# The second layer's first product as seven block products per quad, on operands summed and split beforehand

**Profile.** One profiled execution on the slowest core, in us unless ns is written; L12 is line 12 of the kernel. 1 busy time (PEld: TensorE's weight loads), 2 busy tenths in 40 slices (PEclk: granted clock), 3 DMA queues, 4 the chain that ended last, 5 costly groups with the idle time before them and its releaser, 6 DMA issues.

```text
span 835.8 us, 12624 instructions
## 1 busy us (share of the span) xinstructions
PE 828.7 (99%) x5134; PEld 808.4 (97%) x5134; DVE 416.5 (50%) x464; ACT 374.5 (45%) x555; POOL 312.4 (37%) x295
## 2 busy tenths in 40 slices
PE   8999999999999999999999999999999999999998
PEld 8689999999999999999999999999999999999998
DVE  4966666542234587768666100000012488778763
ACT  4966765554445444444345421221133435353432
POOL 6867687664555600000000674574455400000000
PEclk9999999999999999999999999999999999999999
DMA  8946686474556895454533354665565986744853
GB/s 198 211 105 229 206 255 187 151 238 150 197 176 212 297 379 222 159 219 151 223 129 101 131 204 168 216 225 197 175 203 186 363 315 217 220 191 173 251 124 76
DMA packets 128521, 167.81 MB, mean 201 GB/s; under 512 B 56656, under 2 KB 116432, under 8 KB 123856
## 3 DMA queue, kind: packets, MB, share of 16 engines
q1 hardware_dynamic: 82360, 156.08, 54.8%
q10 hardware_dynamic: 46104, 10.92, 6.1%
HBM read 96.21 MB, written 70.78 MB: 200 GB/s over the span
## 4 chain that ended last, share of the span: by engine, by line
PE 93%; DMA 2%; SPq 2%; POOL 1%; ACTq 1%; issue 0%; ACT 0%; DVE 0%; DVEq 0%; POOLq 0%
PE ps L1287 48%; PE ps L1305 41%; DMA v_raw<-in_v_dram 2%; PE ps L1234 1%; SPq L444 1%; PE ps L1190 1%; PE ps L1215 1%; ACTq L864 1%; POOL v_raw L561 1%; PE ps L1164 0%; SPq L439 0%; PE ps L1328 0%; POOL v_raw L564 0%; POOL W L631 0%; SPq L448 0%
## 5 line engine op out<-in xcount | busy, mean ns | idle before, releaser
L1287 PE MATMUL ps<-xs,W 128*128 128x384 f32 x2304 | 407.9, 336 | 0.5 <-POOL W L631 0.5
L1287 PEld LDWEIGHTS ps<-xs,W 128*128 128x128 f32 x2304 | 398.5, 188 | 5.5 <-issue 3.9
L1305 PE MATMUL ps<-xs,Tm 128*128 128x384 f32 x1968 | 341.4, 334 | 0.0
L1305 PEld LDWEIGHTS ps<-xs,Tm 128*128 128x128 f32 x1968 | 341.1, 188 | 0.0
L807 ACT ACTIVATE xs<-ops 128x768 fp32r<-128x768 f32 (+1 forms) x148 | 111.7, 826 | 165.7 <-PE ps L1305 165.7
L643 POOL TENSOR_TENSOR ops<-ops 128x384 f32<-128x384 f32 x48 | 59.3, 1235 | 331.8 <-ACT ops L839 250.6
L1035 DVE TENSOR_TENSOR xs<-X,xs 128x768 fp32r<-128x768 f32 x38 | 44.0, 1184 | 193.7 <-ACT xs L807 193.7
L1035 DVE TENSOR_TENSOR xs<-ops,xs 128x768 fp32r<-128x768 f32 (+1 forms) x148 | 130.3, 942 | 0.0
L839 ACT ACTIVATE ops<-ps 128x768 f32<-128x768 f32 x48 | 39.1, 815 | 143.3 <-PE ps L1287 143.3
L1080 DVE SCALAR_TENSOR_TENSOR ops<-ps,t_a 128x768 f32<-128x768 f32 x48 | 45.9, 956 | 99.9 <-ACT t_a L831 98.2
L829 ACT ACTIVATE t_a<-ps 128x768 f32<-128x768 f32 x48 | 39.1, 814 | 93.3 <-PE ps L1287 93.3
(11 more groups left out here) (87 smaller groups left out, 470.6 us busy)
## 6 DMA issues: line engine op xcount, KB each, us to landing
gops<-ops SPq DMA_DIRECT2D x48, 1344.0 KB, 5.8
ops<-gops SPq DMA_DIRECT2D x36, 1536.0 KB, 6.5
X<-gops SPq DMA_DIRECT2D x22, 384.0 KB, 6.4
w_raw<-in_moe_w_in_dram SPq DMA_DIRECT2D x16, 512.0 KB, 4.2
t_raw<-in_moe_w_out_dram SPq DMA_DIRECT2D x6, 1024.0 KB, 11.4
out_dram<-y_out ACTq DMA_DIRECT2D x88, 48.0 KB, 2.2
k_raw<-in_k_dram SPq DMA_DIRECT2D x8, 288.0 KB
q_raw<-in_q_dram SPq DMA_DIRECT2D x16, 144.0 KB, 6.3
```

The lines of the kernel that those rows point to most:

```text
L1287: last = mm(banks[:, tb, :], W[:, slot, part, c, f * P:(f + 1) * P], x[:, x_part, at:at + TB], start=c == 0 and s == 0, stop=c == KC - 1 a ...
L1305: last = mm(banks[:, d, :], Tm[:, t, part, j, d * P:(d + 1) * P], g[:, g_part, at * TB:(at + 1) * TB], start=at == 0 and s == 0, stop=at = ...
```

**Old kernel.**

- time before, median of 3: 837.37 us
- time of the profiled execution: 838.02 us
- its span: 835.8 us
- PE busy: 828.7 us (99%)
- DVE busy: 416.5 us (50%)
- ACT busy: 374.5 us (45%)
- POOL busy: 312.4 us (37%)
- first products (L1287), both layers: 2304 matmuls, 407.9 us busy
- second products (L1305), without the last step: 1968 matmuls, 341.4 us busy
- granted clock of PE: 9 of 9 tenths in every slice

**Task.**

```python
def _attn_ref(q, k, v):                       # q, k, v: (4, 8, 576, 64)
    k_p = k.reshape(B, H, Sp, 8, D).mean(axis=3)
    v_p = v.reshape(B, H, Sp, 8, D).mean(axis=3)
    scores = (1.0 / np.sqrt(D)) * np.matmul(q, k_p.transpose(0, 1, 3, 2))
    attn = np.exp(scores - np.max(scores, axis=-1, keepdims=True))
    attn = attn / (np.sum(attn, axis=-1, keepdims=True) + 1e-09)
    return np.matmul(attn, v_p)

def _moe_ref(x, w_in, w_out):                 # (2304, 512), (512, 2048), (2048, 512)
    h = x @ w_in
    g = np.where(h >= 1, h, np.where(h <= -1, 0.0, (h + 1) ** 2 / 4.0))
    return g @ w_out

def _moe2_ref(x, w_in, w_out):                # the same sizes
    h = x @ w_in
    g = np.maximum(h, 0.0) + np.log1p(np.exp(-np.abs(h)))   # softplus
    return g @ w_out

def reference(...):
    x = attention output as (2304, 512)
    return _moe2_ref(_moe_ref(x))
```

**Change tried.** In layer two a quad (256 columns of the weights and a tile of 768 tokens, each halved, and 512 inputs, halved) is computed as seven products of blocks of 128 columns, 384 tokens and 256 inputs, where it was eight. Four sums of blocks of x (T1 to T4) per tile and four of w (WS1 to WS4) per slot are made by GpSimd; ScalarE and VectorE split all seven operands of x and of w. All 21 split operands of x are held on chip through the stage, so the buffers are laid out anew (the cells of tile 2 lie where X was, those of tile 1 in the fill buffers), and the quads run slot by slot, through the tiles there and back. Products P1 + P6 and others that share terms are joined by a copy from bank to bank before further accumulation (`seed`), copies out of PSUM (`copy_u2`, `copy_u3`), and additions (`add_h22`, `add_h12`); then softplus is taken of each quarter block by itself. X is read back for the second product after quad 22 is done. The second product of layer two goes through the tiles from the last to the first, and its first step is woven into the last quad. Layer one keeps its matmuls; its slot order, its buffers' places and the way in which attention writes X differ.

```diff
+A12, A11, A22, WS1, WS3, WS2, WS4 = range(PRODUCTS)
+W_GROUPS = ((A12, A22), (A22, WS1), (WS1, PRODUCTS))
+B11, B12, B21, B22, T1, T2, T3, T4 = "b11", "b12", "b21", "b22", "t1", "t2", "t3", "t4"
+BLOCK_OF = {B11: (1, 1), B12: (0, 1), B21: (1, 0), B22: (0, 0)}
+FINAL_P = {B22: 1, B11: 4, B12: 5, B21: 6}
+SPLITS = ((0, B22), (0, B11), (0, T1), (0, T3), (0, B21), (0, T4), (0, T2),
+          (1, B11), (1, T1), (1, T4), (1, T2), (2, T1), (1, B21), (1, T3), (1, B22),
+          (2, B11), (2, T4), (2, T2), (2, T3), (2, B21), (2, B22))
+SPLIT_AT = {x: n + 1 for n, x in enumerate(SPLITS)}
+SUMS = ((0, T1), (0, T3), (0, T2), (0, T4), (1, T1), (1, T2), (1, T4), (2, T1), (2, T2), (1, T3), (2, T3), (2, T4))
+SUM_AT = {x: n + 1 for n, x in enumerate(SUMS)}
+SNAKE = tuple((j, i) for j in range(JJ) for i in (range(NT) if j % 2 == 0 else range(NT - 1, -1, -1)))
...
+        CELLS = {(0, B22): ("spare", 0), (0, B11): ("z", 0), (0, T1): ("z", 1), (0, T3): ("z", 2), (0, T2): ("z", 3),
+                 (0, T4): ("z", 4), (0, B21): ("z", 5),
+                 (1, B11): ("xs0", 0), (1, T1): ("xs0", 1), (1, T4): ("xs0", 2), (1, T2): ("xs0", 3),
+                 (1, B21): ("xs1", 0), (1, T3): ("xs1", 1), (1, B22): ("xs1", 2), (2, T3): ("xs1", 3),
+                 (2, T1): ("X", 0), (2, T2): ("X", 1), (2, T4): ("X", 2), (2, B11): ("X", 3),
+                 (2, B22): ("X", 4), (2, B21): ("X", 5)}
+        Xo, Xo_sum = {}, {}
+        for (i, op), (region, n) in CELLS.items():
+            offset = at_of[region] + n * CELL
+            Xo[i, op] = place(f"Xo{i}_{op}", [P, 2, 2, TB], F32R, offset)
+            if op in (T1, T2, T3, T4):
+                Xo_sum[i, op] = place(f"Xo_sum{i}_{op}", [P, 2, TB], F32, offset + CELL // 2)
...
+            def load_second_weights(j):
+
+                if j < 2:
                     sp.wait_ge(t_added, 4)
-                sp.dma_start(w_raw[:, n % 2, :, :], win_src[layer][slot]).then_inc(w_loaded[n % 2], 16)
+                else:
+                    sp.wait_ge(wo_lo, len(W_GROUPS) * (j - 1))
+                sp.dma_start(w_raw[:, j % 2, :, :], win_src[1][j]).then_inc(wo_loaded[j % 2], 16)
...
+            def load_tile_first(i, last):
+
+                stored = range(JJ - 2) if not last else (JJ - 2,)
+                for j in stored:
+                    u = use_of(1, SNAKE.index((j, i)))
+                    sp.wait_ge(ops_stored[slot_of(u)], 16 * stores_until(u))
+                sp.wait_ge(*quads_done(SNAKE.index((JJ - 1, NT - 1)) + 1))
+                rows = slice(stored[0], stored[-1] + 1)
+                sp.dma_start(x_flat(i)[:, rows, :], gops[1][0, i, :, rows, :]
+                             ).then_inc((tile_last if last else tile_first)[i], 16)
...
+            for m in range(NT + 1, STEPS):
+                load_ops(0, m)
+                if m == NT + SLOTS - 1:
+                    load_raw(0, 2)
+                if m in (STEPS - 4, STEPS - 3):
+                    load_second_weights(m - STEPS + 4)
+            for q in range(QUADS):
+                if q % NT == 0 and q // NT + 2 < JJ:
+                    load_second_weights(q // NT + 2)
+                if q == QUADS - 4:
+                    load_b11(1)
+                if q == QUADS - 3:
+                    load_tile_first(2, False)
+                    for i in (1, 0):
+                        load_tile_first(i, False)
+                        load_tile_first(i, True)
+                    load_tile_first(2, True)
+                store_ops(1, q)
+                if q == QUADS - 2:
+                    load_raw(1, 0)
+                    load_ops(1, NT)
+            load_raw(1, 1)
+            for m in range(NT + 1, STEPS):
+                load_ops(1, m)
+                if m == NT + SLOTS - 1:
+                    load_raw(1, 2)
...
+            def block_sum(i, op):
+
+                if (i, op) in ((0, T1), (0, T3)):
+                    pool.wait_ge(t_lo, 2 * PRODUCTS)
+                if (i, op) in ((0, T2), (0, T4)):
+                    pool.wait_ge(t_lo, 2 * PRODUCTS)
+                    pool.wait_ge(step_done, 6 * NT)
+                if i == 1:
+                    pool.wait_ge(step_done, STEPS - 1 if op != T3 else STEPS)
+                if (i, op) in ((2, T1), (2, T2)):
+                    pool.wait_ge(split_lo, SPLIT_AT[0, T2])
+                if (i, op) == (2, T3):
+                    pool.wait_ge(step_done, STEPS)
+                if (i, op) == (2, T4):
+                    pool.wait_ge(split_lo, SPLIT_AT[1, B22])
+                pool.wait_ge(*x_final(i, B21 if op == T4 else B12))
+                if op == T2:
+                    pool.wait_ge(sum_made, SUM_AT[i, T1])
+                elif op == T4:
+                    pool.wait_ge(sum_made, SUM_AT[i, T2])
+                one, two = {T1: (x_raw(i, B12), x_raw(i, B11)), T3: (x_raw(i, B22), x_raw(i, B12)),
+                            T2: (x_raw(i, B22), Xo_sum.get((i, T1))), T4: (x_raw(i, B21), Xo_sum.get((i, T2)))}[op]
+                nc.gpsimd.tensor_tensor(Xo_sum[i, op][:, :, :], one[:, :, :], two[:, :, :], ALU.subtract
+                                        ).then_inc(sum_made, 1)
+
+            def weight_sums(j):
+
+                raw, s = w_raw[:, j % 2, :, :], Wo_sum[j % 2]
+                a11, a12, a21, a22 = (raw[:, c:c + 2, f * P:(f + 1) * P] for f in range(2) for c in (2, 0))
+                at = {x: s[:, x - WS1, :, :] for x in (WS1, WS3, WS2, WS4)}
+                pool.wait_ge(wo_loaded[j % 2], 16 * (j // 2 + 1))
+                if j == 0:
+                    pool.wait_ge(step_done, 5 * NT)
+                elif j == 1:
+                    pool.wait_ge(step_done, STEPS)
+                else:
+                    pool.wait_ge(*quads_done(NT * (j - 1)))
+                nc.gpsimd.tensor_tensor(at[WS1], a21, a22, ALU.add).then_inc(wo_added, 1)
+                nc.gpsimd.tensor_tensor(at[WS3], a11, a21, ALU.subtract).then_inc(wo_added, 1)
+                pool.wait_ge(wo_added, 4 * j + 1)
+                nc.gpsimd.tensor_tensor(at[WS2], at[WS1], a11, ALU.subtract).then_inc(wo_added, 1)
+                pool.wait_ge(wo_added, 4 * j + 3)
+                nc.gpsimd.tensor_tensor(at[WS4], a12, at[WS2], ALU.subtract).then_inc(wo_added, 1)
+
+            for k in range(QUADS):
+                if 2 * k < SHARED:
+                    shared_values(2 * k)
+                    shared_values(2 * k + 1)
+                    shared_keys(2 * k + 1)
+                s_sums(0, k)
+            weight_sums(0)
+            for i, op in SUMS:
+                block_sum(i, op)
+                if (i, op) == (2, T3):
+                    weight_sums(1)
+            for q in range(QUADS):
+                s_sums(1, q)
+                if q % NT == NT - 1 and (q + 1) // NT + 1 < JJ:
+                    weight_sums((q + 1) // NT + 1)
...
+            def seed(q):
+
+                act.wait_ge(p1_done, q + 1)
+                if q < 2:
+                    act.wait_ge(y_added, y_count(0, STEPS - 3))
+                nc.scalar.activation(bank_b(q), bank_a(q), ACT.Copy).then_inc(seeded, 1)
+
+            def copy_u2(q):
+
+                act.wait_ge(p6_done, q + 1)
+                wait(act, h12_made, q - 1)
+                nc.scalar.activation(u2[q % 2][:, :], bank_b(q), ACT.Copy).then_inc(u2_copied, 1)
+
+            def softplus(q, name, source, done):
+
+                act.wait_ge(done, q + 1)
+                act.wait_ge(*slot_free(use_of(1, q)))
+                nc.scalar.activation(g_block(q, name), source, ACT.Softplus).then_inc(g_made, 1)
+
+            def split_block_hi(i, op):
+
+                if (i, op) == (0, B22) or (i, op) == (0, B11) or (i, op) == (0, B21):
+                    act.wait_ge(t_lo, 2 * PRODUCTS)
+                    act.wait_ge(step_done, 6 * NT)
+                elif i == 1:
+                    act.wait_ge(step_done, STEPS - 1 if op in (B11, T1, T4, T2) else STEPS)
+                elif (i, op) == (2, B11):
+                    act.wait_ge(split_lo, SPLIT_AT[1, B22])
+                    act.wait_ge(sum_made, SUM_AT[1, T4])
+                elif (i, op) == (2, B21):
+                    act.wait_ge(split_lo, SPLIT_AT[2, B11])
+                    act.wait_ge(sum_made, SUM_AT[2, T1])
+                elif (i, op) == (2, B22):
+                    act.wait_ge(sum_made, SUM_AT[2, T3])
+                if op in BLOCK_OF:
+                    act.wait_ge(*x_final(i, op))
+                    source = x_raw(i, op)
+                else:
+                    act.wait_ge(sum_made, SUM_AT[i, op])
+                    source = Xo_sum[i, op][:, :, :]
+                nc.scalar.activation(Xo[i, op][:, 0, :, :], source, ACT.Copy).then_inc(split_hi, 1)
+
+            def split_weights_hi(j, group):
+
+                a, b = W_GROUPS[group]
+                raw, to = w_raw[:, j % 2, :, :], Wo[j % 2]
+                act.wait_ge(wo_loaded[j % 2], 16 * (j // 2 + 1))
+                if j == 0:
+                    act.wait_ge(step_done, 5 * NT)
```

(302 more changed lines are left out.)

620 lines of the change are left out of this document (299 added, 321 removed).

**Effect.** New time over old: 0.9947, so faster.

The changed kernel takes 834.03 us (median of 6 runs), the kernel before 838.04 us on the same chip: a ratio of 0.9947, 95% interval 0.9924 to 0.9971. It is faster by about 4 us, where about 16 were forecast.

What follows compares the result with a forecast made beforehand. The prediction took TensorE, busy for 99% of the span, to bound the kernel. It summed 837.4 - 25.0 (matmuls) + 9 (waits at the stage's ends) = 821.4 us and predicted 821 us, 80% between 814 and 830 us.

Steps and rivals of the forecast that it cites:

- 9 us of waits: TensorE's waits at both ends of layer two's block-product stage: some 5 us at its start, some 4 us at its end.
- what TensorE saves: Layer two's first product: 42 matmuls in place of 48 per quad, 1008 in place of 1152, 25.0 us less.
- no steady stall: Middle of the stage: each join hides behind a block product or two, so TensorE does not wait, 7.3 us a quad.
- 2.5, 3.2 and 5 forecast: Work per steady quad in us: VectorE about 2.5, ScalarE about 3.2, GpSimd 4 x 1.0 plus about 1.
- The rival of a loss in every quad: Copy, add, softplus through in-order queues cost 1.1 us in each of 24 quads, 26 us: 838 us; no separate chance.
- the start of the stage, 5 us forecast: First three quads: late block sums on GpSimd and splits queued between joins make TensorE wait some 5 us.
- the end of the stage, 4 us forecast: Weight split (2 x 1.6 us) ahead of the last joins on VectorE, and late first fills: some 4 us more.

**Why the prediction was wrong.**

The forecast was 821 us, from 837.4 minus 25.0 us of matmuls plus 9 us of waits where the stage begins and ends. Measured were 834.03 us against 838.04 before.

**Right: what TensorE saves.** 1008 matmuls in place of 1152 at 173.3 ns were to save 25.0 us. In the middle of the stage the changed kernel takes 7.28 us for the 42 matmuls of a quad, 173.3 ns each, and a run without the block sums and with the end of the stage reordered took 816.84 us, 21 to 22 us under before.

**Right: no steady stall.** Copies, additions and softplus stand between the block products of every quad, and TensorE did not wait once between 500 and 634 us. In a quad's 7.28 us VectorE was busy for 2.7, ScalarE for 3.5 and GpSimd for 5.1 us, close to the 2.5, 3.2 and 5 forecast. The rival of a loss in every quad did not happen.

**Wrong: the start of the stage, 5 us forecast, 12.95 measured. This is the main cause.** The forecast gave GpSimd's twelve block sums 1.85 us each, let them and the splits queue in program order, and put TensorE's waits at 5 us; it named no price for a low part of a block and had no term for VectorE and GpSimd holding each other up. They do: VectorE's subtraction with both inputs in SBUF took 2.5 to 2.6 us beside a sum and 0.94 alone, and a sum up to 2.5 in place of 1.85. In VectorE's queue stood four such subtractions, an addition into X and three more low parts, and behind them the copy for which TensorE waited 6.0 us at once; another 3.0 us it waited for ScalarE, whose copies stood behind high parts of the stretched sums. When VectorE read one input from PSUM instead, with all sums and waits left in place and two waits added, every such low part took 0.948 us and the loss at the start fell to 4.1 us (the kernel took 824.64 us, some 2.4 us of the gain being shorter waits at the end that the edit doesn't explain). So at least 8.9 us of the 12.95 were this exclusion and what hung on it. Without the sums the loss was 2.7 us: that much belongs to the order and number of the splits. With the exclusion gone, the 4.1 us left are close to the 5 forecast, so the term that was missing is the exclusion.

The Trainium skill, "SBUF — State Buffer", section "SBUF: two separate sides", says that VectorE and GpSimd share a pair of ports under an exclusive lock, and that a VectorE instruction with two SBUF inputs takes part against a GpSimd instruction that reads SBUF. By that rule these subtractions and sums can't overlap, and one with a PSUM input is free of them. The traces agree: a pair of 0.94 and 1.85 us took 2.5 us, near their sum of 2.79, and a subtraction from PSUM took 0.948 us beside a sum. The profile shows the blocked time as duration of the blocked instruction, not as a wait: in the tables of waits VectorE looks simply busy, 17.56 of 18 us.

**Too small: the end of the stage, 4 us forecast, 7.36 measured.** The mechanism was the one named: VectorE split the second product's weights (3.2 us) ahead of the last quad's joins and of the first piece of the second product's operand. TensorE waited 3.3 us for that piece and 1.7 us for two later ones. With these moved in VectorE's and ScalarE's queues, and nothing else changed, the waits vanished and the kernel took 828.34 us, a ratio of 0.9882 in place of 0.9947. What the estimate missed were the clock (1.6 us), the later waits, and the first piece itself: it took 1.60 us where an addition of GpSimd had begun before it, and 0.96 where none had.

**Missed: the clock.** TensorE's granted clock was 1.00 throughout before. In the changed kernel it fell to half (1.2 for 2.4 GHz) twice, during the wait of 6.0 us and after that of 3.3 us; the stretches that hold them show 0.86, 0.87 and 0.93. The twelve matmuls after the first wait took 3.55 us to the next group's start, where with the shorter wait at full clock they took 2.21: 1.3 us. At the end the kernel without block sums had the same waits at full clock and lost 5.8 us in place of 7.36: 1.6 us. These 2.9 us come on top of waits and are contained in the two losses.

The sum now closes: 25.0 - 12.95 - 7.36 = 4.7 us. In the two traces TensorE's last matmul ends 3.76 us earlier (822.70 for 826.46 us), since layer two also begins 0.59 us later (457.87 for 457.28) and 0.3 us are left over. The measured medians differ by 4.0 us. The 0.59 us are within the scatter: in the kernel with only the end reordered, the same up to there, layer two begins at 456.97 us.

**What to carry to other kernels.**

When work is taken from a saturated TensorE and put on idle engines, the average share of those engines didn't show the loss here (VectorE 61%, GpSimd 42%); add up their queues in the 20 us around the hand-over from one stage to the next, in order, with durations measured while their neighbours run. For GpSimd and VectorE both working from SBUF, count the two durations one after the other (2.79 us for a pair that took 2.5), or give VectorE an input in PSUM. An instruction for which TensorE waits goes ahead of splits that are needed later: moving a handful of calls was worth all of the 7.4 us lost at one end.

**What the runs showed of the hardware.**

A stream of VectorE instructions can hold one of GpSimd up until its end. In the changed kernel:

```profile
443.89 3.55 DVE L1316 TENSOR_TENSOR xs<-ops,xs 128x768 fp32r<-128x768 f32 x4
444.20 4.95 POOL L824 TENSOR_TENSOR Xo_sum_t<-X,Xo_sum_t 128x768 f32<-128x768 f32 x1 [9.14 <-DVE X L1374]
```

This block sum started beside four subtractions from SBUF (the fill of the step before) and took 4.95 us in place of 1.85; it ended 1.7 us after the last of them. With the low parts of the blocks read from PSUM it took the same, since these four still read SBUF.

Idle time does not bring the clock down the same way each time. After 3.34 us idle at the end of the stage it was halved in the changed kernel, but not in the one without block sums after the same 3.34 us. Beside the same wait of 6.02 us at the start, the next 24 matmuls took 5.63 us in the changed kernel (473.82 to 479.45) and 6.62 in the one with only the end reordered (472.92 to 479.54), where the granted clock stayed at half for longer. After the waits of 2.52 us and less in layer two it stayed full in the traces of all these kernels.
